# Clustered attention: the mean of the values for queries without keys is added by TensorE inside the weighing

## The edit

The flag "no key" is written twice into the bfloat16 tile that holds the three parts of the maximum; the five columns are transposed together and land as rows 96 to 100 of `QB` (the three parts were rows 96 to 98). The twelve matmuls that sum the values now give 98 rows instead of 128 and write behind column 384 of the turn bank `m` of the same head, ahead of the transposes of the maximum's parts (head 0 has a use of the bank of its own). ScalarE evicts two rows of that sum, GpSimd splits them in three small steps into a high and a low half, and six float32r matmuls (`mean`: 34 rows of `QB` by 34 rows of `sums`, 66 columns) open the accumulation of `pv`, so that flag times sum of values, and S for the denominator, stand in the weighed values. VectorE then makes the denominator, its reciprocal and the output in one multiplication straight into `x`; `o_attn`, `o_mean` and the addition by GpSimd are gone. The split of the last heads' values stands earlier in GpSimd's order.

```diff
--- before.py
+++ after.py
@@ -68,7 +68,8 @@
 
     ROWS_MASK = D + 2 * C
     M_PARTS = 3
-    ROWS_B = ROWS_MASK + M_PARTS
+    N_ROWS = 2
+    ROWS_B = ROWS_MASK + N_ROWS + M_PARTS
 
 
 
@@ -93,7 +94,7 @@
     KB = [sb(f"kB{i}", [P, S], F32R) for i in range(NB)]
     maskb = sb("masks", [P, T, 8 * C], BF16)
     mask_scale = sb("mask_scale", [P, 1], F32)
-    mparts = sb("max_parts", [P, T, M_PARTS], BF16)
+    mparts = sb("none_and_max_parts", [P, T, N_ROWS + M_PARTS], BF16)
     v_hi = [sb(f"v_hi_and_one{i}", [P, T, D + 2], F16) for i in range(NB)]
     v_lo = [sb(f"v_lo{i}", [P, T, D], F16) for i in range(NB)]
     v_top = sb("v_top", [P, 8], F32)
@@ -114,10 +115,12 @@
     v_up = v_bits[:, 1:2].bitcast(F32)
     v_down = v_bits[:, 2:3].bitcast(F32)
     mh = sb("max_halves", [P, T, 2], F32)
-    none = [sb(f"no_key{i}", [P, T], F32) for i in range(NB)]
     denom = sb("denominator", [P, 2, T], F32)
-    o_attn = sb("o_attn", [P, T, D], F32)
-    o_mean = sb("o_mean", [P, T, D], F32)
+    sum_all = sb("v_sum", [P, D], F32)
+    sum_hi = sb("v_sum_hi", [P, D], F32R)
+    sum_off = sb("v_sum_off", [P, D], F32)
+    sums = sb("v_sum_hi_lo", [P, D + 2], F32R)
+    low_row = sb("low_row", [P, 1], F32)
 
     v_abs = [spare[0][:, i * VQ:(i + 1) * VQ] for i in range(2)]
     v_half, v_quarter = spare[1][:, 0:VQ // 2], spare[1][:, VQ // 2:3 * VQ // 4]
@@ -133,8 +136,9 @@
     lg, eq = (lgp[:, n * LG // 2:(n + 1) * LG // 2].rearrange("p (t c) -> p t c", c=C) for n in range(2))
 
     mneg = [a.rearrange("p (n t) -> p n t", n=3) for a in (sc[1][:, 0, 0:3 * T], lgp[:, LG:LG + 3 * T])]
-    pv_o = pv[:, 0:T * (D + 1)].rearrange("p (t c) -> p t c", c=D + 1)
-    pv_s = pv[:, T * (D + 1):T * (D + 1) + D]
+    pv_w = pv[:, 0:T * (D + 2)].rearrange("p (t c) -> p t c", c=D + 2)
+    pv_o = pv_w[:, :, 0:D + 1]
+    turn_s = [turn[i][:, HALF:HALF + D] for i in range(2)]
     turn_h = [turn[i][:].bitcast(BF16) for i in range(2)]
 
     loaded = [sem(f"loaded{i}") for i in range(NB)]
@@ -170,18 +174,19 @@
     pv_hi_done = sem("pv_hi_done")
     pv_done = sem("pv_done")
     out_steps = sem("out_steps")
-    x_done = sem("x_done")
+    sum_steps = sem("sum_steps")
 
     qd, kd, vd = (a.rearrange("b h (p t) d -> (b h) p (t d)", p=P) for a in (q, k, v))
-    MASK_STEPS, MAX_STEPS, OUT_STEPS = 7, 7, 5
-    CONSTS = 5 + 2 * NB
+    MASK_STEPS, MAX_STEPS, OUT_STEPS, SUM_STEPS = 7, 7, 3, 3
+    CONSTS_TO_CLEAR = 7 + 2 * NB
+    CONSTS = CONSTS_TO_CLEAR + NB + 2
 
 
     LAST_STEP = HEADS - 2
 
     FIRST_TURNS = [("a", 0, 0), ("a", 0, 1), ("a", 1, 0), ("a", 1, 1), ("b", 0, 0), ("x", 0, 0), ("x", 0, 1), ("x", 0, 2), 
                    ("x", 0, 3), ("x", 0, 4), ("x", 0, 5), ("x", 0, 6), ("x", 0, 7), ("x", 0, 8), ("b", 1, 0), ("m", 0, 0), 
-                   ("a", 2, 0), ("a", 2, 1), ("x", 1, 0), ("x", 1, 1), ("x", 1, 2), ("x", 1, 3), ("x", 1, 4), ("b", 2, 0), 
+                   ("a", 2, 0), ("a", 2, 1), ("x", 1, 0), ("x", 1, 1), ("x", 1, 2), ("x", 1, 3), ("s", 0, 0), ("x", 1, 4), ("b", 2, 0), 
                    ("x", 1, 5), ("x", 1, 6), ("x", 1, 7), ("x", 1, 8), ("a", 3, 0), ("a", 3, 1), ("m", 1, 0), ("x", 2, 0), 
                    ("x", 2, 1), ("x", 2, 2)]
     def turns_of(s):
@@ -332,7 +337,7 @@
             def end():
                 pass
             run(begin, step, end)
-            ahead.at_end(sp, x_done, v_lo_done, HEADS)
+            ahead.at_end(sp, out_steps, OUT_STEPS * H, v_lo_done, HEADS)
 
         @blk.scalar
         def _(act):
@@ -378,7 +383,19 @@
                     return
                 b, m = use("m", h)
                 act.wait_ge(turned[b], m + 1)
-                nc.scalar.activation(QB[h % NB][ROWS_MASK:ROWS_B, :], turn_h[b][0:M_PARTS, 0:S], ACT.Copy).then_inc(turn_free[b], 1)
+                ins = nc.scalar.activation(QB[h % NB][ROWS_MASK:ROWS_B, :], turn_h[b][0:N_ROWS + M_PARTS, 0:S], ACT.Copy)
+                if h == 0:
+                    ins.then_inc(turn_free[b], 1)
+                else:
+                    evac_sum(h, b)
+
+            def evac_sum(h, b):
+                nc.scalar.activation(sum_all[ROWS_MASK:ROWS_MASK + N_ROWS, :], turn_s[b][ROWS_MASK:ROWS_MASK + N_ROWS, :], ACT.Copy).then_inc(turn_free[b], 1)
+
+            def evac_first_sum():
+                b, m = use("s", 0)
+                act.wait_ge(turned[b], m + 1)
+                evac_sum(0, b)
 
             def split_v(h):
                 if not live(h):
@@ -446,6 +463,7 @@
                 split_v(1)
                 exp_full(0, 2)
                 exp_high(0, 2)
+                evac_first_sum()
                 evac_b(2)
                 exp_full(0, 3)
                 exp_high(0, 3)
@@ -540,14 +558,21 @@
                 pool.wait_ge(v_hi_done, 2 * h + 2)
                 nc.gpsimd.tensor_tensor(v_lo[r][:], v_of(h), v_hi[r][:, :, 0:D], ALU.subtract).then_inc(v_lo_done, 1)
 
-            def add_up(h):
-                if not live(h):
-                    return
-                pool.wait_ge(out_steps, OUT_STEPS * h + OUT_STEPS)
-                nc.gpsimd.tensor_tensor(X(h).rearrange("p (m e) d -> p e m d", e=2), *(a[:].rearrange("p (e m) d -> p e m d", e=2) for a in (o_attn, o_mean)), ALU.add).then_inc(x_done, 1)
-
-
-            pool.sem_inc(x_done, 1)
+            def split_sum(h):
+                if not live(h):
+                    return
+                left(pool, *(("m", h) if h > 0 else ("s", 0)))
+                if h == 0:
+                    pool.wait_ge(v_lo_done, 2)
+                else:
+                    pool.wait_ge(p_lo_pool, max(rest_count[o, kt] for o in range(h) for kt in range(T) if not rest_by_dve(o, kt)))
+                if h == HEADS - 1:
+                    pool.wait_ge(p_lo_pool, rest_count[HEADS - 2, T - 2])
+                link = link_from(pool, sum_steps, SUM_STEPS * h)
+                two = lambda a, n=D: a[ROWS_MASK:ROWS_MASK + N_ROWS, 0:n]
+                link(nc.gpsimd.tensor_copy(two(sum_hi), two(sum_all)))
+                link(nc.gpsimd.tensor_tensor(two(sum_off), two(sum_hi).bitcast(F32), two(low_row, 1).to_broadcast([N_ROWS, D]), ALU.mult))
+                link(nc.gpsimd.tensor_tensor(two(sums), two(sum_all), two(sum_off), ALU.subtract))
 
             def begin():
                 v_topmost(0)
@@ -557,20 +582,21 @@
                 split_v(0)
                 rest(0, 0, 1)
                 split_v(1)
+                split_sum(0)
                 rest(0, 2, 3, 4, 5)
 
             def step(s):
+                split_sum(s)
                 rest(s, 0, 1, 2)
-                add_up(s - 1)
                 split_v(s + 1)
                 rest(s, 3, 4, 5)
 
             def end():
-                rest(HEADS - 2, 0, 1, 2, 3, 4)
-                add_up(HEADS - 3)
+                split_sum(HEADS - 2)
+                rest(HEADS - 2, 0, 1, 2)
                 split_v(HEADS - 1)
-                add_up(HEADS - 2)
-                add_up(HEADS - 1)
+                rest(HEADS - 2, 3, 4)
+                split_sum(HEADS - 1)
 
             run(begin, step, end)
 
@@ -582,6 +608,13 @@
             nc.vector.memset(CC[:].rearrange("p h g c a -> p (h g c a)").bitcast(F32), 0.0).then_inc(consts, 1)
             for i in range(NB):
                 nc.vector.memset(KB[i][ROWS_MASK:ROWS_B, :].bitcast(F32), 1.0).then_inc(consts, 1)
+            nc.vector.memset(low_row[ROWS_MASK:ROWS_MASK + N_ROWS, :], 1.0).then_inc(consts, 1)
+            nc.vector.memset(sums[D:ROWS_MASK + N_ROWS, :].bitcast(F32), 0.0).then_inc(consts, 1)
+            dve.wait_ge(consts, CONSTS_TO_CLEAR)
+            for i in range(NB):
+                nc.vector.memset(KB[i][ROWS_MASK:ROWS_MASK + N_ROWS, :].bitcast(F32), 0.0).then_inc(consts, 1)
+            nc.vector.memset(low_row[ROWS_MASK:ROWS_MASK + 1, :], 0.0).then_inc(consts, 1)
+            nc.vector.memset(sums[ROWS_MASK:ROWS_MASK + 1, D:D + 2].bitcast(F32), float(S)).then_inc(consts, 1)
             dve.wait_ge(cen_loaded, 16)
             nc.vector.tensor_tensor_reduce(out=cenw[:], in0=cen[:], in1=cen[:], scale=1.0, scalar=0.0, op0=ALU.mult,
                                            op1=ALU.add, accum_out=cen_s[:, 0:1]).then_inc(cen_done, 1)
@@ -636,7 +669,6 @@
                 dve.sem_inc(v_scaled, 1)
                 link(nc.vector.tensor_scalar_add(v_scale[:, 2:3], v_scale[:, 0:1], -float(14 << 23)))
                 link(nc.vector.tensor_copy(v_bits[:, 2:3], v_scale[:, 2:3]))
-                link(nc.vector.tensor_scalar(v_scale[:, 3:4], v_down, 1.0 / S, None, ALU.mult))
 
             def masks(h):
                 if not live(h):
@@ -680,9 +712,9 @@
                 m = mneg[0 if h == 0 else 1]
                 link = link_from(dve, max_steps, MAX_STEPS * h)
                 link(nc.vector.tensor_reduce(m[:, 0, :], mh[:], AX.X, ALU.max, negate=True))
-                link(nc.vector.tensor_scalar(none[r][:], m[:, 0, :], NONE, None, ALU.is_gt))
```

(56 more changed lines are left out.)

## The computation

```python
# B, H, S, D = 2, 8, 768, 64; 16 clusters
q_assign = np.argmax(np.einsum('bhsd,hcd->bhsc', q_n, c_n), axis=-1)
k_assign = np.argmax(np.einsum('bhsd,hcd->bhsc', k_n, c_n), axis=-1)
mask = q_assign[:, :, :, None] == k_assign[:, :, None, :]
scores = scale * np.matmul(q, k.transpose(0, 1, 3, 2))
scores = np.where(mask, scores, -1000000000.0)
scores = scores - np.max(scores, axis=-1, keepdims=True)
attn = np.exp(scores)
attn = attn / (np.sum(attn, axis=-1, keepdims=True) + 1e-09)
out = np.matmul(attn, v)
```

## The kernel as it stood

| | |
|---|---|
| median of 3 runs | 659.59 us (659.54 to 661.38) |
| the profiled execution | 659.57 us, span 657.6 us |
| PE busy | 633.1 us (96%) |
| PE weight loads | 522.3 us (79%) |
| DVE busy | 435.4 us (66%) |
| ACT busy | 397.1 us (60%) |
| POOL busy | 279.6 us (43%) |

### Its profile

One profiled execution on the slowest core, in us unless ns is written; L12 is line 12 of the kernel. 1 busy time (PEld: TensorE's weight loads), 2 busy tenths in 40 slices (PEclk: granted clock), 3 DMA queues, 4 the chain that ended last, 5 costly groups with the idle time before them and its releaser, 6 DMA issues. The chain is left out here.

```text
span 657.6 us, 14714 instructions
## 1 busy us (share of the span) xinstructions
PE 633.1 (96%) x5327; PEld 522.3 (79%) x5336; DVE 435.4 (66%) x839; ACT 397.1 (60%) x555; POOL 279.6 (43%) x271
## 2 busy tenths in 40 slices
PE   8799999999999999899999999988999999999995
PEld 5478888888988886489999999646888888788884
DVE  7778888888888777765566655668348347753711
ACT  4488998999989896241345313434548448663722
POOL 4657888788887891131211121002122223312212
PEclk9899999999999999999999999998999999999998
DMA  8954554455543559658489975912753853961100
GB/s 255 211 132 120 128 131 112 104 135 130 127 97 85 157 187 384 250 159 303 167 305 362 339 277 177 386 65 68 268 191 123 300 178 146 341 260 40 34 34 33
DMA packets 59646, 119.95 MB, mean 182 GB/s; under 512 B 8388, under 2 KB 26820, under 8 KB 59585
## 3 DMA queue, kind: packets, MB, share of 16 engines
q1 hardware_dynamic: 52656, 103.09, 48.4%
q0 software_dynamic: 4672, 12.70, 6.0%
q10 hardware_dynamic: 2256, 3.34, 1.6%
HBM read 87.64 MB, written 13.63 MB: 154 GB/s over the span
## 5 line engine op out<-in xcount | busy, mean ns | idle before, releaser
L534 POOL TENSOR_TENSOR probs_lo<-probs,probs_hi 128x768 f16<-128x768 f32 x89 | 145.2, 1651 | 33.7 <-PE pv L896 27.5
L401 ACT ACTIVATE probs<-scores 128x768 f32<-128x768 f32 x96 | 77.6, 808 | 7.8 <-PE scores L861 6.9
L410 ACT ACTIVATE probs_hi<-scores 128x768 f16<-128x768 f32 x96 | 77.7, 810 | 6.9 <-PE pv L886 6.6
L671 DVE TENSOR_REDUCE max_halves<-turn 128x1 f32<-128x512 f32 x96 | 64.7, 686 | 16.3 <-PE turn L834 15.9
L1715 PEld LDWEIGHTS hT_ps_layer<-xT_layer,w 128*128 128x128 f32 x640 | 72.9, 192 | 0.9 <-DVE xT_layer L1517 0.2
L1715 PE MATMUL hT_ps_layer<-xT_layer,w 128*128 128x128 f32 x640 | 73.1, 275 | 0.0
L1309 ACT ACTIVATE w_hi<-w 128x1024 fp32r<-128x1024 f32 x64 | 62.5, 1048 | 15.4 <-issue 13.6
L1785 POOL DMA_INDIRECT out_dram<-x,y_token_layer x17 | 23.4, 1376 | 100.3 <-ACT x L1346 100.3
L1569 DVE TENSOR_TENSOR xT_lo_layer<-rank_ps_layer,xT_hi_layer 128x512 fp32r<-128x512 f32 x16 | 11.1, 692 | 73.7 <-ACT xT_hi_layer L1339 71.4
L861 PE MATMUL scores<-qA,kA 128*128 128x384 f32 x192 | 54.9, 367 | 0.6 <-ACT probs_hi L410 0.6
L1751 PE MATMUL hT_ps_layer<-w_hi,xT_hi_layer 128*128 128x512 f32 x128 | 50.0, 390 | 0.4 <-DVE xT_lo_layer L1531 0.4
(11 more groups left out here) (277 smaller groups left out, 1552.5 us busy)
## 6 DMA issues: line engine op xcount, KB each, us to landing
w<-in_moe_w_dram SPq DMA_DIRECT2D x32, 2048.0 KB, 10.6
qk_raw<-in_q_dram SPq DMA_DIRECT2D x16, 192.0 KB, 2.5
w<-in_v_dram ACTq DMA_DIRECT2D x4, 768.0 KB, 7.3
qB<-qk_hi SPq DMA_DIRECT2D x32, 96.0 KB, 2.3
kB<-qk_hi SPq DMA_DIRECT2D x32, 96.0 KB, 2.2
qA<-qk_hi SPq DMA_DIRECT2D x32, 96.0 KB, 2.5
kA<-qk_hi SPq DMA_DIRECT2D x32, 96.0 KB, 2.2
qA<-qk_lo SPq DMA_DIRECT2D x32, 96.0 KB, 2.2
```

The costliest lines, as they stand in the source:

```text
L401: nc.scalar.activation(probs[slot][:].rearrange("p (n c) -> p n c", n=2), sc[kt % 2][:, :, 0:HALF], ACT.Exp, scale=SCALE).then_inc(probs_f ...
L410: nc.scalar.activation(p_hi[slot][:].rearrange("p (n c) -> p n c", n=2), sc[kt % 2][:, :, 0:HALF], ACT.Exp, scale=SCALE).then_inc(probs_hi ...
L534: nc.gpsimd.tensor_tensor(p_lo[slot][:], probs[slot][:], p_hi[slot][:], ALU.subtract).then_inc(p_lo_pool, 1)
L671: ins = nc.vector.tensor_reduce(mh[:, t + part // 2, 0:1], turn[b][:, 0:WIDE], AX.X, ALU.max)
```

## Timing with the edit

Change in run time: +3.9%.

| | before | after |
|---|---|---|
| median of 4 runs | 659.57 us (658.35 to 661.38) | 685.23 us (684.20 to 686.99) |
| ratio after / before | | 1.0389, 95% interval 1.0360 to 1.0418 |
| span of the profiled execution | 657.6 us | 685.0 us |
| PE busy | 633.1 us | 660.0 us |
| DVE / POOL busy | 435.4 / 279.6 us | 430.6 / 274.8 us |

The change costs 25.7 us, 3.9%. VectorE and GpSimd have less to do, as the change says; TensorE has 27 us more.

A forecast was written before the change was run, and what follows sets the result against it. The prediction took TensorE as the limit and summed 659.6 us before, plus 6.8 us for unabsorbed work in the heads, minus 1.7 us at the end of attention, to 664.7 us. It predicted 664.5 us, range 658.0 to 670.0.

The forecast's parts named there:

- TensorE sets the pace: Steady stretches of attention, 56 to 212 us: TensorE is the limit, busy 38.9 to 39.0 us of each 39 us.
- The six new matmuls priced at 0.67 us per head: TensorE, each head: six float32r matmuls of 66 columns at 0.11 us each, like the cluster logits, add 0.67 us.
- Only 0.45 us of them per head unabsorbed: Steady step on TensorE: about 0.45 us per head stays unabsorbed; 15 x 0.45 = 6.8 us added.
- The twelve matmuls that sum the values stay as they are: TensorE, each head: they stay at 0.34 us of issue and, moved ahead of the maximum's transposes, may fill a wait.
- ScalarE's new eviction holds the PSUM bank of the maxima for longer: ScalarE, each head: perhaps 0.2 us, fits in 1.1 us of idle, but holds the turn bank longer.
- At the end of attention 1.7 us go with VectorE's second pass and GpSimd's addition: End of attention, 254.10 to 255.79 us: both stand bare there, so removing them saves 1.7 us.

## Looking back

### Why the prediction was wrong

The prediction said slower, and it was right in the direction; it gave 664.5 us with 670 as the upper bound, and the kernel took 685.2 us. The main cause of the outcome is TensorE's issue time: six float32r matmuls per head that nothing hid. With them left out, and all else as changed, the kernel took 671.8 us; they are 13.5 of the 25.7 us. The step that failed is the discount on them: the prediction took 0.45 us per head as what would show, and 0.88 us showed. Three more costs were put at nothing: the dearer sum of the values, a wait for a bank, and the start.

**"TensorE sets the pace": right.** It was busy 38.9 us of every 39 before and after, while the busy time of VectorE, ScalarE and GpSimd in the same stretches fell by 1.0 to 4.3 us, and with the six matmuls out the step shortened by their full time. (The prediction gave the step as 13 us, a stretch of 39 us divided by three; the distance of the heads' reciprocals is 13.96 us. The sum did not use it.)

**The six new matmuls priced at 0.67 us per head, by the distance of the cluster logits' matmuls: nearly right.** The six stand 0.112 us apart, just as the 64-column ones that were taken as the measure. But the first distance (133 ns) and the one to the next kind of matmul (207 ns) are longer, which makes 0.786 us, and the way from the maxima into the group costs 0.09 us more: 0.88 us per head.

**Only 0.45 us of them per head unabsorbed: wrong, the step that failed first.** The prediction counted on TensorE's small waits and on freer engines to swallow a third. The waits of 0.16 and 0.27 us that it read from the trace are idle times of the weight loader, which runs beside the matmuls; the matmul engine itself was busy 38.9 us of every 39 and had nothing to fill. The measured absorption is nil: with the six left out, the step fell from 15.25 to 14.36 us, by 0.89 us. Over all heads that is 12.1 us between the first and the last, and 13.5 us in the medians, where the prediction had 6.8.

**The twelve matmuls that sum the values stay as they are: right in number, wrong in price.** They kept their number and lost their pace, since the stationary operand had been cut from 128 columns of ones to 98. The weight load of 98 columns took 126 ns against 98 ns, and a matmul every 46 ns replaced one every 29 ns; with the gaps at both ends the sum went from 0.37 to 0.67 us per head. With 128 columns put back and nothing else, the kernel took 681.4 us, 3.9 less, and the sum 0.46 us per head. The remaining 0.09 us are the gap between the sum and the transposes that now follow it. The cut that looks like less work is the slower form. This was in the diff (the slice of `ones` ends at 98) and was not read. The Trainium skill, "TensorE: Matmul & The Clock Gate", section "Weight-path perf modes — Fast Weight Load (FWL) and DoubleRow", says that the fast weight load applies when there are 128 weights and the type isn't FP32; the trace agrees, with 98 ns for 128 float16 columns and 126 ns for 98. By that rule the dearer sum could have been expected.

**ScalarE's new eviction holds the PSUM bank of the maxima for longer: named, but left without a price.** It is 0.22 us long, and in every steady step the next maxima on TensorE start 52 ns after its end; this wait is 0.09 us per head, and it stayed when the mean was out and the sum had its 128 columns.

**The start: missing from the sum.** The prediction spoke of the steady step and of the end only; in the profiled execution the first head was ready 11 us later. Three things act there. First, seven more small preparations stand ahead of the centroids on VectorE, 2.8 us. With the last five of them moved behind the first maxima the kernel took 682.3 us, 3.0 us less; but three like them added alone to the kernel before cost 1.1 us, and with the spread of the runs that could be nothing. Second, the first head's weighing now hangs on a chain over four engines (sum on TensorE, eviction on ScalarE, split on GpSimd, mean on TensorE) that in later heads is long done. In the changed kernel's own trace only 0.2 us of this wait shows, behind a stretch of low clock that had made TensorE late; in all four variants that kept the wait, it stood bare with 1.3 to 1.4 us. With the six matmuls out, 128 columns and late memsets the kernel took 667.7 us, and without TensorE's wait for the split 664.0 us: 3.8 us for a wait that shows 1.4 (one of the four runs doesn't show the gain). Third, TensorE's granted clock was at the lower of its two levels from 34 to 44 us. It fell behind four microseconds (30 to 34 us) in which the engine was busy for 1.5 us. But the kernel with the six matmuls left out issues the same instructions up to there, was busy for 2.3 us of the same four, and kept the full clock; another variant kept it with 1.8 us of four. So this stretch is partly luck of that execution, and its cause stays open. What the eight traces show together is that the low clock and the late first head go together: with at most 3.4 us of it between 12 and 56 us the first head was ready at 54.4 to 56.6 us, with 6.8 to 10.2 us at 59.9 to 62.9 us, and in the changed kernel, with 13.6 us, at 65.4 us.

**At the end of attention 1.7 us go with VectorE's second pass and GpSimd's addition: wrong.** They stood bare only in their own rows. TensorE's queue ends with fourteen blank matmuls, which in the kernel before ended at 255.94 us, behind GpSimd's addition at 255.79 us, and the experts' first matmul followed 0.30 us after them in both kernels. Two paths of nearly equal length met there, and only one of them was shortened.

What remains open: with the six matmuls, the 98 columns, the early memsets and the wait for the split all undone, the kernel was still 5.4 us slower than before (664.0 against 658.6 us). The steady step is 0.19 us longer (14.15 against 13.96 us); 0.09 of it is the gap behind the sum (0.46 against 0.37 us) and 0.09 the wait for the bank, read from the trace and not tried alone. In the profiled executions that is 1.8 us over the first twelve steps; 0.7 us more lie in the last three and 2.2 us ahead of the first head, where no cause is shown. The single gains add to 20.4 us and the three together gave 16.5; each single difference is uncertain by about 3 us, so this gap may be noise, and the stretches of low clock at the start differ between executions. Whether the mean in float16, with 128 columns, would have been cheap enough was not tried.

### What to carry to other kernels

On an engine that is full, count every added instruction at the distance from start to start, with the change of kind at both ends of the group, and take nothing off for waits unless a row of the matmul engine itself, not of its weight loader, shows what it would fill. Work moved from idle engines to the full one costs its full price, however small each piece is. Read the slices of a diff: a narrower stationary operand can load more slowly (here 98 columns against 128), and a chain that is hidden in the steady state can lie bare for the first tile, where in four traced variants the lower clock came with it. Compare the trace of a variant that issues the same instructions before a low stretch of clock is blamed on the change.

### What the runs showed of the hardware that was not expected

- A float16 weight load of 98 columns takes longer than one of 128: 126 ns against 98 ns, and the matmuls behind it start 46 ns apart instead of 29 ns.
- Filling TensorE's queue with blank matmuls to the end of a stage can make them the last thing that the next stage waits for: they took 3.2 us behind the last weighing.
- Taking away a wait of 1.4 us of TensorE gave 3.8 us in the medians: in the traced execution the wait was followed by a stretch of 8 us at a mean granted clock of 0.57; without the wait the same stretch had 1.00.
- The same instructions kept the full clock in one execution and ran for 10 us (34 to 44 us) at the lower level in another.
